# Dense mixture: the first layer in seven block products in place of eight, tokens in three passes of 768

### Which function is being tuned?

```python
def _attn_ref(q, k, v, M_prev, z_prev, beta): ...      # x: 2304 tokens of 512
def _moe_ref(x, modality_id, w_gate, ...): ...         # one expert of 8 for each token

def _moe2_ref(x, w_gate, w1, w2):
    N, D = x.shape                                     # 2304, 512
    E = w_gate.shape[1]                                # 8
    logits = x @ w_gate
    logits = logits - logits.max()
    P = np.exp(logits)
    for _ in range(8):
        P /= P.sum(1, keepdims=True) + 1e-09
        P /= P.sum(0, keepdims=True) + 1e-09
        P *= N / E
    out = np.zeros((N, D), dtype=np.float32)
    for e in range(E):
        h = np.maximum(x @ w1[e], 0.0)                 # 512 x 1024
        ye = h @ w2[e]                                 # 1024 x 512
        out += P[:, e:e + 1] * ye
    return out
```

### Which lines change?

The first layer of each half, tokens by w1, is cut in 2x2 blocks: the 512 inputs in two, the 512 hidden columns of the half in two, and the tokens in two blocks of 384. One level of Strassen's scheme in Winograd's form gives the four result blocks from seven block products. The blocks of w1 are combined by GpSimd in four operations a half, the blocks of the tokens by VectorE in four operations a pass; all seven of each are split in hi and lo. Each product of one hidden column of 128 is 6 matmuls of 384 columns. The products are put together by ScalarE (a copy of the first) and VectorE (five additions), and TensorE adds three of them into banks that hold an earlier sum or product. The tokens are now outermost: three passes of 768 tokens, each over all eight experts, so the weights are loaded and split in each pass. The lo part of w2 is taken by GpSimd in place of VectorE. The accumulator holds 768 tokens, and the output of a pass is stored when it ends. The logits are taken straight from the turned tokens, in matmuls with 8 columns, and the loop over the experts is written out.

The core of the diff:

```diff
--- before.py
+++ after.py
...
+    A11, S2, A12, S3, S1, A22, S4 = range(7)
+    B11, T2, B21, T3, T1, T4, B22 = range(7)
...
+        ssum = sb("ssum", [P, 3, CH, FW])
+        ah = sb("ah", [P, 7, CH, FW], F32R)
+        al = sb("al", [P, 7, CH, FW], F32R)
+        w2h = sb("w2h", [P, FC, 512], F32R)
+        w2l = sb("w2l", [P, FC, 512], F32R)
+        xt = sb("xt", [P, DC, N])
+        bh = sb("bh", [P, 7, CH, G], F32R)
+        bl = sb("bl", [P, 7, CH, G], F32R)
+        hh = sb("hh", [P, FC, 2 * G], F32R)
+        hl = sb("hl", [P, FC, 2 * G], F32R)
+        acc = sb("acc", [P, TP, DM])
+        ring = sb("ring", [P, RING, DM])
...
+        def raw_block(i):
+            lo, hi = slice(0, CH), slice(CH, DC)
+            return {A11: w1r[:, lo, 0:FW], A12: w1r[:, hi, 0:FW], S3: w1r[:, lo, FW:FH], A22: w1r[:, hi, FW:FH],
+                    S1: ssum[:, 0], S2: ssum[:, 1], S4: ssum[:, 2]}[i]
+        def x_block(p, i):
+            a, b = slice(2 * p * G, (2 * p + 1) * G), slice((2 * p + 1) * G, (2 * p + 2) * G)
+            lo, hi = slice(0, CH), slice(CH, DC)
+            return {B11: xt[:, lo, a], T3: xt[:, lo, b], B21: xt[:, hi, a], B22: xt[:, hi, b],
+                    T1: u3c22[:], T2: c21c12[:], T4: u3c22[:]}[i]
...
+            def sums(k):
+                for j in range(DC):
+                    pool.wait_ge(s_w1[j], 16 * (k + 1))
+                after(pool, s_al, 7 * k)
+                lo, hi = slice(0, CH), slice(CH, DC)
+                g.tensor_tensor(ssum[:, 0], w1r[:, lo, FW:FH], w1r[:, hi, FW:FH], ALU.add).then_inc(s_ss, 1)
+                pool.wait_ge(s_ss, 4 * k + 1)
+                g.tensor_tensor(ssum[:, 1], ssum[:, 0], w1r[:, lo, 0:FW], ALU.subtract).then_inc(s_ss, 1)
+                g.tensor_tensor(w1r[:, lo, FW:FH], w1r[:, lo, 0:FW], w1r[:, lo, FW:FH], ALU.subtract).then_inc(s_ss, 1)
+                pool.wait_ge(s_ss, 4 * k + 2)
+                g.tensor_tensor(ssum[:, 2], w1r[:, hi, 0:FW], ssum[:, 1], ALU.subtract).then_inc(s_ss, 1)
+            def w2_lo(k):
+                for j in range(FC):
+                    pool.wait_ge(s_wh, FC * k + j + 1)
+                    g.tensor_tensor(w2l[:, j, :], w2r[:, j, :], w2h[:, j, :].bitcast(F32), ALU.subtract).then_inc(s_wl, 1)
...
+            for t in range(TP):
+                fetch(t)
+            sums(0)
+            for t in range(TP, TP + RING):
+                fetch(t)
+            w2_lo(0)
+            for t in range(TP + RING, NT):
+                fetch(t)
+            sums(1)
             pool.wait_ge(s_k, 2)
-            nc.gpsimd.partition_all_reduce(amax, pmax, P, bass.bass_isa.ReduceOp.max).then_inc(s_am, 1)
+            g.partition_all_reduce(amax, pmax, P, bass.bass_isa.ReduceOp.max).then_inc(s_am, 1)
+            for k in range(1, STEPS):
+                w2_lo(k)
+                if k + 1 < STEPS:
+                    sums(k + 1)
...
+            def product(k, j, i, bank, first):
+                if j == 0:
+                    pe.wait_ge(s_al, 7 * k + i + 1)
+                    if k % (2 * E) == 0:
+                        pe.wait_ge(s_bl, 7 * (k // (2 * E)) + i + 1)
+                col = slice(j * P, (j + 1) * P)
+                for d in range(CH):
+                    t_.matmul(bank, ah[:, i, d, col], bh[:, i, d, :], start=(first and d == 0), stop=False,
+                              skip_group_check=True)
+                    t_.matmul(bank, ah[:, i, d, col], bl[:, i, d, :], start=False, stop=False, skip_group_check=True)
+                    m = t_.matmul(bank, al[:, i, d, col], bh[:, i, d, :], start=False, stop=(d == CH - 1),
+                                  skip_group_check=True)
+                m.then_inc(s_pr, 1)
...
+            def hidden(k, j):
+                n = 2 * k + j
+                after(pe, s_hl, 4 * (n - 1) + 1)
+                product(k, j, A11, bank_a, True)
+                fill(k, 7 * j)
+                after(pe, s_add, 5 * (n - 1) + 1)
+                product(k, j, S2, bank_b, True)
+                fill(k, 7 * j + 1)
+                pe.wait_ge(s_p1, n + 1)
+                product(k, j, A12, bank_a, False)
+                fill(k, 7 * j + 2)
+                after(pe, s_add, 5 * (n - 1) + 4)
+                product(k, j, S3, bank_c, True)
+                fill(k, 7 * j + 3)
+                after(pe, s_add, 5 * (n - 1) + 5)
+                product(k, j, S1, bank_d, True)
+                fill(k, 7 * j + 4)
+                pe.wait_ge(s_add, 5 * n + 2)
+                product(k, j, A22, bank_c, False)
+                fill(k, 7 * j + 5)
+                pe.wait_ge(s_add, 5 * n + 3)
+                product(k, j, S4, bank_d, False)
+                fill(k, 7 * j + 6)
+            def output(k, t):
+                after(pe, s_acc, TP * k + t - 1)
+                tok = slice(t * P, (t + 1) * P)
+                for q, f in enumerate((0, 2, 1, 3)):
+                    if t == 0:
+                        pe.wait_ge(s_wl, FC * k + f + 1)
+                        pe.wait_ge(s_hl, 8 * k + (4 if q < 2 else 5 if f == 1 else 7))
+                    if t == GT and q == 2:
+                        pe.wait_ge(s_hl, 8 * k + 8)
+                    o = pso[:, t % 2, :]
+                    t_.matmul(o, hh[:, f, tok], w2h[:, f, :], start=(q == 0), stop=False)
+                    t_.matmul(o, hh[:, f, tok], w2l[:, f, :], start=False, stop=False)
+                    m = t_.matmul(o, hl[:, f, tok], w2h[:, f, :], start=False, stop=(q == FC - 1))
+                m.then_inc(s_o, 1)
...
+            for k in range(STEPS):
+                for j in range(2):
+                    hidden(k, j)
+                for t in range(TP):
+                    output(k, t)
...
+            def w1_hi(k, i):
+                if i in (A11, A12, A22):
+                    for j in ((0, 1) if i == A11 else (2, 3)):
+                        act.wait_ge(s_w1[j], 16 * (k + 1))
+                else:
+                    act.wait_ge(s_ss, 4 * k + SUMS_FOR[i])
+                after(act, s_pr, 14 * k)
+                a_.activation(ah[:, i], raw_block(i), ACT.Copy).then_inc(s_ah, 1)
+            def x_hi(p, i):
+                if i in (T2, T3, T1, T4):
+                    act.wait_ge(s_bs, 4 * p + XSUMS_FOR[i])
+                else:
+                    act.wait_ge(s_xt, TP * (p + 1))
+                after(act, s_pr, 14 * 2 * E * p)
+                a_.activation(bh[:, i], x_block(p, i), ACT.Copy).then_inc(s_bh, 1)
...
+            def hidden_hi(n, i, src, f, tok):
+                if src is bank_a:
+                    act.wait_ge(s_pr, 7 * n + 3)
+                else:
+                    act.wait_ge(s_add, 5 * n + i)
+                a_.activation(hh[:, f, tok], src, ACT.Relu).then_inc(s_hh, 1)
+            def hidden(k, j):
+                n = 2 * k + j
+                a, b = slice(0, G), slice(G, 2 * G)
+                act.wait_ge(s_pr, 7 * n + 1)
+                after(act, s_add, 5 * (n - 1) + 1)
+                a_.activation(p1[:], bank_a, ACT.Copy).then_inc(s_p1, 1)
+                if j == 0:
+                    w2_hi(k, 0)
+                    w2_hi(k, 1)
+                fill(k, 7 * j)
+                fill(k, 7 * j + 1)
+                hidden_hi(n, 0, bank_a, j, a)
+                fill(k, 7 * j + 2)
+                if j == 0:
+                    w2_hi(k, 2)
+                    w2_hi(k, 3)
+                fill(k, 7 * j + 3)
+                fill(k, 7 * j + 4)
+                hidden_hi(n, 3, c22, 2 + j, b)
+                fill(k, 7 * j + 5)
+                hidden_hi(n, 4, c21, 2 + j, a)
+                fill(k, 7 * j + 6)
+                hidden_hi(n, 5, c12, j, b)
...
+            def x_sum(p, n):
+                a, b = slice(2 * p * G, (2 * p + 1) * G), slice((2 * p + 1) * G, (2 * p + 2) * G)
+                lo, hi = slice(0, CH), slice(CH, DC)
+                if n == 1:
+                    dve.wait_ge(s_xt, TP * (p + 1))
+                    v_.tensor_tensor(x_block(p, T1), xt[:, lo, b], xt[:, lo, a], ALU.subtract).then_inc(s_bs, 1)
...
+            def hidden(k, j):
+                n = 2 * k + j
+                a, b = slice(0, G), slice(G, 2 * G)
+                fill(k, 7 * j)
+                dve.wait_ge(s_p1, n + 1)
+                dve.wait_ge(s_pr, 7 * n + 2)
+                after(dve, s_add, 5 * n)
+                v_.tensor_tensor(u2[:], bank_b, p1[:], ALU.add).then_inc(s_add, 1)
+                fill(k, 7 * j + 1)
+                fill(k, 7 * j + 2)
+                dve.wait_ge(s_pr, 7 * n + 4)
+                dve.wait_ge(s_add, 5 * n + 1)
+                if j == 0 and k % (2 * E) == 0:
+                    dve.wait_ge(s_bl, 7 * (k // (2 * E) + 1))
+                v_.tensor_tensor(u3, bank_c, u2[:], ALU.add).then_inc(s_add, 1)
+                fill(k, 7 * j + 3)
+                dve.wait_ge(s_pr, 7 * n + 5)
+                dve.wait_ge(s_add, 5 * n + 2)
+                after(dve, s_hl, 4 * (n - 1) + 2)
```

(176 more changed lines are left out.)

230 lines of the change are left out of this document (109 added, 121 removed).

### Where does the old version spend its time?

The page is one execution under the profiler, slowest core; times in us unless marked ns, Lnnn a source line. Parts: engine busy times, 40 slices in busy tenths (PEclk is TensorE's granted clock), DMA queues, the critical chain, the costliest instruction groups (busy, mean ns, idle before and its releaser), DMA issues.

```text
span 2323.0 us, 34598 instructions
## 1 busy us (share of the span) xinstructions
PE 2215.2 (95%) x12343; PEld 2030.7 (87%) x12343; DVE 975.3 (42%) x2068; ACT 603.5 (26%) x1463; POOL 230.0 (10%) x258
## 2 busy tenths in 40 slices
PE   7998996599988999999999999999999999999999
PEld 6888895589977899999999899999999999999998
DVE  7777854355535444333333333333333333333322
ACT  5666642244423211111111111111111111111110
POOL 3544423211103000000000000000000000000000
PEclk9999998799998999999999999999999999999999
DMA  4422205755513000000000000000000000000001
GB/s 110 116 70 69 53 22 101 168 161 174 169 44 127 19 19 28 23 19 19 24 28 19 19 23 23 23 19 23 23 24 19 19 28 21 21 19 23 10 28 55
DMA packets 127083, 116.16 MB, mean 50 GB/s; under 512 B 82656, under 2 KB 82656, under 8 KB 126944
## 3 DMA queue, kind: packets, MB, share of 16 engines
q1 hardware_dynamic: 120832, 96.89, 15.2%
q0 software_dynamic: 6112, 17.33, 2.4%
HBM read 92.90 MB, written 21.28 MB: 49 GB/s over the span
## 4 chain that ended last, share of the span: by engine, by line
PE 65%; issue 4%; POOL 1%; DVE 0%; POOLq 0%; ACT 0%
PE c_psh L968 11%; PE c_psh L970 11%; PE c_psh L969 11%; PE c_pso L969 11%; PE c_pso L970 11%; PE c_pso L968 11%; POOL c_acc L1390 1%; PE c_psl L1460 0%; DVE c_small L1604 0%; DVE c_acc L1668 0%; DVE c_prob L1602 0%; DVE c_rsum L1596 0%; DVE c_rrec L1600 0%; POOLq L1267 0%; DVE c_hl L1653 0%
## 5 line engine op out<-in xcount | busy, mean ns | idle before, releaser
L1530 ACT ACTIVATE c_hh<-c_psh 128x384 fp32r<-128x384 f32 x384 | 189.0, 492 | 1288.7 <-PE c_psh L970 1288.7
L968 PE MATMUL c_psh<-c_xh,c_wh 128*128 128x384 f32 x1536 | 516.1, 336 | 1.5 <-DVE c_xl L1564 1.5
L970 PE MATMUL c_psh<-c_xh,c_wl 128*128 128x384 f32 x1536 | 514.5, 335 | 0.0
L969 PE MATMUL c_psh<-c_xl,c_wh 128*128 128x384 f32 x1536 | 514.2, 335 | 0.0
L970 PE MATMUL c_pso<-c_wh,c_hl 128*128 128x512 f32 x1152 | 449.2, 390 | 0.0
L968 PE MATMUL c_pso<-c_wh,c_hh 128*128 128x512 f32 x1152 | 449.2, 390 | 0.0
L969 PE MATMUL c_pso<-c_wl,c_hh 128*128 128x512 f32 x1152 | 449.1, 390 | 0.0
L1653 DVE SCALAR_TENSOR_TENSOR c_hl<-c_psh,c_hh 128x384 fp32r<-128x384 f32 x384 | 214.0, 557 | 521.2 <-ACT c_hh L1530 521.2
L1668 DVE SCALAR_TENSOR_TENSOR c_acc<-c_pso,c_pe_col,c_acc 128x512 f32<-128x512 f32 x270 | 202.6, 750 | 502.8 <-PE c_pso L970 502.8
L968 PEld LDWEIGHTS c_psh<-c_xh,c_wh 128*128 128x128 f32 x1536 | 288.9, 188 | 4.0 <-issue 2.4
L969 PEld LDWEIGHTS c_psh<-c_xl,c_wh 128*128 128x128 f32 x1536 | 288.9, 188 | 1.7
(11 more groups left out here) (208 smaller groups left out, 2365.0 us busy)
## 6 DMA issues: line engine op xcount, KB each, us to landing
weights_raw<-in_moe_w SPq DMA_DIRECT2D x128, 256.0 KB, 3.7
dense_raw<-in_moe_w SPq DMA_DIRECT2D x128, 256.0 KB, 2.6
y_sorted<-b_y POOLq DMA_DIRECT2D x24, 256.0 KB, 3.9
y_sorted<-dense_raw SPq DMA_DIRECT2D x7, 768.0 KB, 5.2
out<-c_acc SPq DMA_DIRECT2D x18, 256.0 KB, 2.0
weights_raw<-in_q SPq DMA_DIRECT2D x32, 128.0 KB, 2.4
weights_raw<-in_k SPq DMA_DIRECT2D x32, 128.0 KB, 2.5
weights_raw<-in_v SPq DMA_DIRECT2D x32, 128.0 KB, 2.5
```

The lines of the kernel that those rows point to most:

```text
L968: nc.tensor.matmul(o, sh, mh, start=(start and j == 0), stop=False)
L969: nc.tensor.matmul(o, sh, ml, start=False, stop=False)
L970: m = nc.tensor.matmul(o, sl, mh, start=False, stop=(stop and j == len(pairs) - 1))
L1530: a_.activation(hh[:, blk % 2, j, :], psh[:, j, 0:G], ACT.Relu).then_inc(s_hh, 1)
```

### How long did it take before?

| | before |
|---|---|
| time, median of 3 runs | 2326.25 us |
| the profiled execution: time beside its span | 2323.0 us is its span; the times of the runs lie from 2323.68 to 2330.2 us |
| TensorE matmuls (PE) busy | 2215.2 us, 95% of the span, 12343 matmuls |
| VectorE (DVE) busy | 975.3 us, 42% |
| ScalarE (ACT) busy | 603.5 us, 26% |
| GpSimd (POOL) busy | 230.0 us, 10% |
| chain that ended last | PE 65%; hidden matmuls (c_psh) 11% on each of three lines, output matmuls (c_pso) 11% on each of three lines; issue 4% |
| from 1200 to 1500 us | PE busy 300.00 us, VectorE 97.74 us, ScalarE 48.94 us, granted clock 1.00 |

### What was expected?

The prediction took TensorE to bound the dense stage, so fewer matmuls shorten the kernel. Its terms summed as 2326 - 100 + 51, about 2277 us, with a range from 2247 to 2325 us.

### Did it help?

The kernel now needs 2.3% less time.

The changed kernel takes 2272.2 us (median of four runs, 2271.0 to 2275.7 us), against 2326.2 us before. The ratio is 0.9771, with a 95% interval from 0.9756 to 0.9786: 54 us less, where 100 us of matmuls were taken out. The profiled execution has a span of 2274.2 us.

A forecast was written before the change was run, and what follows sets the result against it.

The forecast's parts named there:

- The 100 us taken out: Dense stage: 84 hidden matmuls in place of 96 a step, 576 fewer over 48 steps at 173 ns each, 100 us less.
- Waits between products: Between block products TensorE waits for a VectorE addition or ScalarE copy: 0.1 to 0.2 us for each of 96 groups, 15 us.
- Pass borders: At each of two pass borders VectorE has some 20 us of work for 15 us of output matmuls: 12 us for both.
- The start: Start waits for six tiles in place of three, and for products VectorE feeds at 2.7 us a block: 12 us.
- The first steps: First steps, with turning, tiny logits matmuls and Sinkhorn between shorter units: 12 us lost.
- GpSimd fits in the step: Each step: GpSimd's eight operations of 512, about 9.5 us, fit in 29 us.
- strongest case against itself: GpSimd's sums come late or slow VectorE: 3 us more in each of 48 steps, near 2420 us; slower had chance 0.12.

### Why was the prediction right?

The kernel went from 2326.2 to 2272.2 us. The main cause is the 576 hidden matmuls that the seven-product scheme leaves out, each worth its pitch of 0.173 us: a steady step takes 30.96 us, and with eight products in otherwise the same kernel it takes 33.03 us, 99.4 us more over 48 steps. That kernel took 2335.7 us, so the scheme alone brings 63.6 us. The rest of the change (tokens in three passes, loops written out, shorter logits, the lo part of w2 by GpSimd) costs 9 us on its own; which of these costs them was not taken apart.

- **The 100 us taken out.** The prediction counted 576 matmuls at the spacing of the kernel before. The steady part of the stage became 99.2 us shorter. Right, since TensorE had no waits there before and has none there now: from 1500 to 1700 us it is busy for 200.00 us.
- **Waits between products, forecast at 15 us.** A steady step is 0.08 us above the sum of its matmuls, 4 us over 48 steps, and the kernel before had as much (0.22 us in each of its 16 halves, 3.5 us). So the term is nearly zero; this is the one over-sized by most. The addition that TensorE waits for takes 0.56 us against a product of 1.04 us, and the hand-overs fit in the rest. The prediction feared a lack of slack, with nine VectorE operations of 5.0 us in 7.3 us of products. The slack was even less in the first of the two hidden columns of a step, where GpSimd's operations stretch three of the nine: they took about 7.0 us there and 5.0 us in the other. TensorE did not wait even so.
- **Pass borders, forecast at 12 us.** The prediction set VectorE's work at a border, some 20 us, against the output matmuls, which it took at 15 us; they take 16.3 us. Measured 13.6 us, twice 6.8: a wait of 4.5 us for the first output addition, which stands behind part of VectorE's token blocks, and 1.7 us lost at half the clock after it, which the prediction didn't have. Without the token work the kernel took 2258.4 us, 13.8 us less, and both borders were gone. The size came out close, the place is one wait and not an excess of work over the whole border.
- **The start, forecast at 12 us.** The first hidden matmul came 12.2 us later than before (24.8 against 12.6 us after the stage began). The size is right, the reason only in part: with eight products and the rest of the change kept the start was 22.7 us, so 10 of the 12 us belong to the rest of the change, which puts six tiles and their logits ahead of the first product, and 2 to the seven blocks. With three quarters of those logits left out the first product came 6.3 us earlier and the kernel took 2272.6 us, the same: TensorE then waited 2.0 us for a block of w1 and 10.2 us, in place of 7.2, for the seventh tile, and both come from VectorE. So start and first step are one term, and to shorten the logits alone moves the wait.
- **The first steps, forecast at 12 us.** Measured 18.2 us, the term that was under-sized. Steps two and three are 12.9 us of what it has above steady steps. With one Sinkhorn iteration in place of eight they fell from 38.4 and 36.4 to 31 us each and the kernel to 2258.7 us. With eight products a step they were only 1.6 us above steady. The iterations stand in VectorE's order ahead of additions that TensorE waits for only in the scheme. The trace adds which of them hurt: two of the eight ran beside GpSimd's weight operations and took 4.5 us in place of 2.4, and at just these two TensorE waited 3.2 us, and then ran 3.4 us at half the clock. Eight products had two iterations held up by GpSimd as well, and no such wait. No run kept the iterations and moved GpSimd's operations away, so how much each of the two costs alone is open. The prediction named the iterations and gave them no price of their own. The first step itself is 29.1 us above a steady one, and 27.9 us with eight products, so its length is not the scheme's. With the turning and the iterations moved five units back the three steps together took 136.8 us against 134.9, so to move that work gains nothing.
- **GpSimd fits in the step.** The prediction took 9.5 us a step for its eight operations; by the groups of the profile it is about 11 us (four at 1.30 us and four at 1.3 to 1.6 us) in a step of 31 us. No weight block came late in a steady step. The prediction's strongest case against itself was that GpSimd comes late or slows VectorE down, for 3 us a step. It does slow VectorE down, three operations a step by some 2 us together, but TensorE waits for none of them, and only beside the Sinkhorn iterations does it reach TensorE.

The forecast of 51 us of losses stands against 44 us measured in the stage (12.2 + 18.2 + 13.6). Two errors, 15 us too much between products and 8 us too little at the edges (6 in the first steps, 2 at the borders), partly cancel, so that 2277 us lay 5 us above the measured time. That it came so close is in part luck; that the matmuls' price stands and the losses sit at the edges is not.

What stays open: how much of the start and of the first step is due to TensorE's clock, which stayed at 0.50 from 697.1 to 748.3 us in the changed kernel and from 690.8 to 714.7 us in the kernel before. By the spacing of the hidden and output matmuls in the first three steps the lower clock costs some 3 us more than before, about as much as is lost behind the two waits of 3.2 us; what it costs in the turning and the logits is not in this figure, and no run changed the clock alone. Why the stages ahead, whose code did not change, end within a range of 8 us is not known.

### What carries over to other kernels?

Where TensorE never waits and the other engines have time, fewer matmuls can be worth their full spacing, as they were here. A dependent addition between two products cost nothing here, where it was shorter than the product that ran meanwhile (0.56 against 1.04 us) and its engine came to it in time. The price was paid at the edges: where blocks are made, where passes change, and where older side work stands in the order ahead of what is now waited for. Look at those places one by one, and expect that a wait taken away at one of them comes back at the next, if the engine behind it has the same work to do.

### What did the runs show of the hardware?

- **GpSimd and VectorE in each other's way.** From 860 to 2240 us in the changed kernel the VectorE operation that takes the lo part of 384 hidden values (scalar_tensor_tensor) reads both inputs from SBUF 264 times. In 132 of them no GpSimd operation overlaps, and each takes 0.55 us; in the other 132 one does, and each takes 0.87 to 1.66 us and ends 0.42 us after the end of a GpSimd operation. The mean of 990 ns, in the group of 176 of them, is a mixture of the two. With one input in PSUM it takes 547 ns in all 88 cases, GpSimd busy beside it each time, and the additions out of PSUM stay at 557 ns. The same operation in the two hidden columns of one step, first with GpSimd at work, then without:

```profile
1620.59 0.87 DVE L1762 SCALAR_TENSOR_TENSOR c_hl<-c_u3c,c_hh 128x384 fp32r<-128x384 f32 x1
...
1627.90 0.55 DVE L1762 SCALAR_TENSOR_TENSOR c_hl<-c_u3c,c_hh 128x384 fp32r<-128x384 f32 x1
```

  A Sinkhorn operation of 144 elements does the same: 0.31 us alone, 1.02 to 1.08 us beside GpSimd, with its end some 0.16 us after the end of GpSimd's operation. The Trainium skill (GPSIMD Engine Reference, Key points) has GpSimd share its SBUF interfaces with VectorE, with contention where an instruction has two SBUF inputs or uses a two-port mode; these rows agree. An operation of 18 elements with one tensor input was held as well (0.79 us in place of 0.18), which the two-port case may explain; no run here tells its mode.
- **A short wait costs more than its length.** After each of TensorE's 4.5 us waits at the two pass borders the granted clock was 0.50 for 3.4 us, and output matmuls were 0.43 us apart in place of 0.227, so that a border cost 6.8 us. After the two waits of 3.2 us in steps two and three it was 0.50 for 3.4 us as well. Windows of 30 us around the border (length, then busy us and count of PE, PEld, DVE, ACT, POOL, then granted clock, DMA share, GB/s), of the changed kernel, then of the one without the token work:

```profile
1235.00:1265.00 30.00, 25.48 (x125) 23.01 (x125) 23.23 (x34) 13.58 (x24) 10.96 (x8) 0.94 0.18 58
```

```profile
1234.00:1264.00 30.00, 30.00 (x152) 27.12 (x151) 19.96 (x31) 9.85 (x20) 10.95 (x8) 1.00 0.24 79
```

- **Spacing of these matmuls.** 384 columns take 173 ns from start to start and 512 columns 227 ns at the full clock, before and after. The Trainium skill (TensorE: Matmul & The Clock Gate, Back-to-back issue gap) gives N / 2.4 + 2.5 ns for a matmul by itself, which would be 162.5 and 215.8 ns, and about 131 ns at 512 columns for a stream in which every matmul has its weight load, as here. The traces show 11 ns more than the first and 96 ns more than the second, and the traces decide.
